# Attention and two MLPs on one core: the second MLP's two products in plain float32 instead of three split products

**Profiler page.** One profiled execution on the slowest core, in us unless ns is written; L12 is line 12 of the kernel. 1 busy time (PEld: TensorE's weight loads), 2 busy tenths in 40 slices (PEclk: granted clock), 3 DMA queues, 4 the chain that ended last, 5 costly groups with the idle time before them and its releaser, 6 DMA issues.

```text
span 742.6 us, 12743 instructions
## 1 busy us (share of the span) xinstructions
PE 732.0 (99%) x4790; PEld 670.0 (90%) x4790; DVE 346.2 (47%) x782; ACT 289.8 (39%) x639; POOL 220.7 (30%) x192
## 2 busy tenths in 40 slices
PE   9979999999999999999999999999999999999998
PEld 7868988898889999999999999999988888888886
DVE  4627666766672213302212122124566565665653
ACT  5328787778783222312212223124223322222321
POOL 4935999999960693000000000000000000000000
PEclk9999999999999999999999999999999999999999
DMA  8699678777730256000000000004100000000001
GB/s 254 192 224 275 163 190 210 174 189 191 188 102 1 81 183 246 2 1 0 0 0 0 0 0 0 0 1 147 80 15 14 28 17 26 28 14 28 14 29 43
DMA packets 27787, 62.21 MB, mean 84 GB/s; under 512 B 5360, under 2 KB 13552, under 8 KB 27248
## 3 DMA queue, kind: packets, MB, share of 16 engines
q1 hardware_dynamic: 27760, 61.86, 29.7%
HBM read 45.38 MB, written 11.75 MB: 77 GB/s over the span
## 4 chain that ended last, share of the span: by engine, by line
PE 91%; DMA 3%; ACT 2%; POOL 1%; SPq 1%; issue 1%; DVE 1%; DVEq 0%; ACTq 0%; POOLq 0%
PE ps L699 27%; PE ps L762 13%; PE ps L817 13%; PE ps L791 13%; PE ps L624 6%; PE ps L656 5%; PE ps L598 3%; PE ps L599 2%; PE ps L800 2%; DMA kraw<-kT 1%; PE ps L669 1%; ACT prob L875 1%; PE ps L549 1%; PE ps L607 1%; PE ps L606 1%; PE ps L677 1%
## 5 line engine op out<-in xcount | busy, mean ns | idle before, releaser
L523 POOL TENSOR_TENSOR st<-st,mhalf 128x1 f32<-128x1 f32 x18 | 9.9, 551 | 433.0 <-DVE st L1205 433.0
L699 PE MATMUL ps<-x_hi,wa_hi 128*128 128x384 f32 x384 | 128.7, 335 | 0.4 <-issue 0.4
L699 PE MATMUL ps<-x_hi,wa_lo 128*128 128x384 f32 x384 | 128.3, 334 | 0.0
L699 PE MATMUL ps<-x_lo,wa_hi 128*128 128x384 f32 x384 | 128.3, 334 | 0.0
L1127 DVE TENSOR_TENSOR ab<-a_sb,ps 128x384 f32<-128x384 f32 x48 | 26.6, 554 | 189.6 <-ACT a_sb L908 189.6
L875 ACT ACTIVATE prob<-prob,nmax 128x128 f32<-128x128 f32 (+2 forms) x144 | 82.8, 576 | 30.5 <-DVE nmax L1092 30.4
L699 PEld LDWEIGHTS ps<-x_hi,wa_hi 128*128 128x128 f32 x384 | 72.1, 188 | 0.7 <-issue 0.7
L908 ACT ACTIVATE a_sb<-ps 128x384 f32<-128x384 f32 x48 | 23.6, 492 | 124.9 <-PE ps L699 124.9
L699 PEld LDWEIGHTS ps<-x_lo,wa_hi 128*128 128x128 f32 x384 | 72.1, 188 | 0.0
L699 PEld LDWEIGHTS ps<-x_hi,wa_lo 128*128 128x128 f32 x384 | 72.1, 188 | 0.0
L762 PE MATMUL ps<-ab_hi,wo_lo 128*128 128x384 f32 x192 | 64.2, 334 | 0.0
(11 more groups left out here) (132 smaller groups left out, 1466.4 us busy)
## 6 DMA issues: line engine op xcount, KB each, us to landing
qraw<-qT SPq DMA_DIRECT2D x32, 288.0 KB, 4.3
kraw<-kT SPq DMA_DIRECT2D x32, 288.0 KB, 4.5
kb<-kst SPq DMA_DIRECT2D x16, 288.0 KB
out<-osb SPq DMA_DIRECT2D x18, 256.0 KB, 2.0
vv<-v_main SPq DMA_DIRECT2D x16, 256.0 KB, 4.6
raw<-w SPq DMA_DIRECT2D x8, 512.0 KB, 5.4
gw_dram<-gw_split SPq DMA_DIRECT2D x4, 1024.0 KB, 4.8
w_two<-w3T SPq DMA_DIRECT2D x5, 512.0 KB, 4.6
```

What stands on the lines that cost most here:

```text
L699: mm = e.matmul(o, x[:, f, ws], y[:, k, :], start=(k == 0 and t == 0), stop=(k == KT - 1 and t == 2))
```

**Old kernel.**

- time of the profiled execution / its span: 744.44 us / 742.6 us
- TensorE matmul, busy: 732.0 us (99%), 4790 records
- VectorE, ScalarE, GpSimd, busy: 346.2, 289.8, 220.7 us
- chain that ended last, shares: TensorE 91%, DMA 3%, ScalarE 2%
- its lines: L699 and L762 (first MLP): 27% and 13%
- its lines: L791 (h) and L817 (last product): 13% and 13%
- 530 to 742.6 us: TensorE, VectorE, ScalarE busy: 209.41, 126.32, 58.66 us
- granted TensorE clock, 530 to 742.6 us: 1.00

**Task.**

```python
h = x @ w_in                                  # 2304x512 @ 512x1024
e = np.exp(h - np.max(h, axis=-1, keepdims=True))
sm = e / (np.sum(e, axis=-1, keepdims=True) + 1e-09)
solu = h * sm
mu = np.mean(solu, axis=-1, keepdims=True)
var = np.mean((solu - mu) ** 2, axis=-1, keepdims=True)
ln = (solu - mu) / np.sqrt(var + 1e-06) * g_ln
return (ln @ w_out).astype(np.float32)        # 2304x1024 @ 1024x512
```

**Patch.** The second MLP is taken in float32 without splits. h is computed as two column tiles of 64 tokens for each block and half; the last product is one product of 128x128 by 128x512 for each block. The splits of w_in, y, z and w_out go, with their buffers and semaphores; w_in and the scaled w_out are held once, y and the transposed z are each copied once by ScalarE. GpSimd scales w_out in place, the store to DRAM is half as large, and w_in is loaded earlier. h of the first two row tiles stands earlier in TensorE's order (before, and behind the first, of the last four products of the first MLP). Attention and the first MLP are as before.

```diff
             def h_rows(n):
-                e.wait_ge(ylo_ready, n + 1)
+                e.wait_ge(y_ready, n + 1)
                 since(e, solu_ready, n)
                 for k in range(KT):
-                    e.wait_ge(wilo_ready, k + 1)
+                    if isinstance(n, int) and n == 0:
+                        e.wait_ge(wi_loaded[k], 16)
                     for half in range(2):
                         cols = slice(512 * half, 512 * half + 512)
-                        for t, (x, y) in enumerate(((y_hi, wb_hi), (y_hi, wb_lo), (y_lo, wb_hi))):
-                            mm = e.matmul(ps[:, half, :], x[:, k, :], y[:, k, cols],
-                                          start=(k == 0 and t == 0), stop=(k == KT - 1 and t == 2))
+                        for c in range(2):
+                            mm = e.matmul(ps[64 * c:64 * c + 64, half, :], y[:, k, 64 * c:64 * c + 64],
+                                          wi[:, k, cols], start=(k == 0), stop=(k == KT - 1))
                 mm.then_inc(h_ready, 1)
...
                     ws = slice(512 * (f % 2), 512 * (f % 2) + 512)
-                    for t, (x, y) in enumerate(((hi, wb_hi), (hi, wb_lo), (lo, wb_hi))):
-                        mm = e.matmul(ps[:, 4 + buf, :], x[:, f, :], y[:, NWI + f // 2, ws],
-                                      start=(f == 0 and t == 0), stop=(f == FT - 1 and t == 2))
+                    mm = e.matmul(ps[:, 4 + buf, :], zT[buf][:, f, :], gw[:, f // 2, ws],
+                                  start=(f == 0), stop=(f == FT - 1))
...
-            for m in range(KT):
+            e.wait_ge(ab_ready, FT * TILES - 1)
+            h_rows(0)
+            mlp1_out(TILES - 1, 0)
+            h_rows(1)
+            for m in range(1, KT):
                 mlp1_out(TILES - 1, m)
-                if m == 1:
-                    e.wait_ge(ab_ready, FT * TILES)
-                if m == 1 or m == 2:
-                    h_rows(m - 1)
...
-            def y_split(n):
+            def y_copy(n):
                 since(e, h_ready, n)
-                e.activation(y_hi[:, :, :], xcols(n * P, P), ACT.Copy).then_inc(yhi_ready, 1)
+                e.activation(y[:, :, :], xcols(n * P, P), ACT.Copy).then_inc(y_ready, 1)
...
-            def zt_lo(n, half=None, buf=0):
-                e.wait_ge(zthi_ready, n + 1 + (half or 0))
-                h = slice(0, 2) if half is None else slice(half, half + 1)
-                view = lambda x: x[:, :, :].rearrange("p (h n) m -> p h (n m)", h=2)[:, h, :]
-                e.tensor_tensor(view(zT_lo[buf]), ps[:, 2:4, :][:, h, :], view(zT_hi[buf]).bitcast(f32), ALU.subtract)\
-                    .then_inc(ztlo_ready, 1)
```

More of the change, by code:

```diff
@@ L123, in attention_mlp @@
             wa_lo = sb(ph, "wa_lo", [P, NWA, CHUNK], f32r)
-        wb_hi = sb(ctx, "wb_hi", [P, NWI + NWG, CHUNK], f32r)
-        wb_lo = sb(ctx, "wb_lo", [P, NWI + NWG, CHUNK], f32r)
+        with ExitStack() as ph:
+            gw = sb(ph, "gw", [P, NWG, CHUNK])
+            ex = sb(ph, "ex", [P, F])
+            solu = sb(ph, "solu", [P, F])
+            z = sb(ph, "z", [P, F])
+            y = sb(ph, "y", [P, KT, P])
+            zT = [sb(ph, f"zT{i}", [P, FT, P]) for i in range(2)]
+            osb = sb(ph, "osb", [P, DM])
+            hneg = sb(ph, "hneg", [P, 1])
+            hsum = sb(ph, "hsum", [P, 1])
+            bst = sb(ph, "bst", [P, 2, 6])
+            st = sb(ph, "st", [P, 8])
+        sb(ctx, "weights", [P, 2 * NWA, CHUNK])
         with ExitStack() as ph:
@@ L162, in attention_mlp @@
             wo_lo = sb(ph, "wo_lo", [P, NWO, CHUNK], f32r)
[L163 to L182, removed]
+            wi = sb(ph, "wi", [P, NWI, CHUNK])
         s_loaded = sem("s_loaded")
@@ L207, in attention_mlp @@
         raw_loaded = sems("raw_loaded", RAWS)
-        gw_scaled, whi_ready, wlo_ready = sem("gw_scaled"), sem("whi_ready"), sem("wlo_ready")
+        whi_ready, wlo_ready = sem("whi_ready"), sem("wlo_ready")
         gw_stored, gw_loaded = sems("gw_stored", 2), sems("gw_loaded", NWG)
-        wi_loaded, wihi_ready, wilo_ready = sems("wi_loaded", NWI), sem("wihi_ready"), sem("wilo_ready")
+        wi_loaded = sems("wi_loaded", NWI)
         xhi_ready, xlo_ready = sem("xhi_ready"), sem("xlo_ready")
@@ L214, in attention_mlp @@
         x2_mm, x2_ready = sem("x2_mm"), sem("x2_ready")
-        yhi_ready, ylo_ready, h_ready = sem("yhi_ready"), sem("ylo_ready"), sem("h_ready")
+        y_ready, h_ready = sem("y_ready"), sem("h_ready")
         hneg_ready, e_ready, solu_ready = sem("hneg_ready"), sem("e_ready"), sem("solu_ready")
         ln_step, var_ready, std_ready = sem("ln_step"), sem("var_ready"), sem("std_ready")
-        z_ready, zt_mm, zthi_ready, ztlo_ready = sem("z_ready"), sem("zt_mm"), sem("zthi_ready"), sem("ztlo_ready")
+        z_ready, zt_mm, zt_ready = sem("z_ready"), sem("zt_mm"), sem("zt_ready")
         out_mm, out_copied, stored = sem("out_mm"), sem("out_copied"), sem("stored")
@@ L362, in store_gw @@
                 e.wait_ge(wlo_ready, NWA + NWO + m + 1)
[L363 to L367, removed]
+                e.dma_start(gw_dram[m], raw[:, m % RAWS, :]).then_inc(gw_stored[m % 2], 16)
+            e.wait_ge(x_ready, PAIRS)
             for m in range(NWG):
+                if m >= RAWS:
+                    e.wait_ge(gw_stored[m % 2], 16 * (m // 2))
                 load_raw(NWA + NWO + m)
-                if m > 0:
+                if m % 2 == 1:
                     store_gw(m - 1)
-            store_gw(NWG - 1)
+                    store_gw(m)
+            for c in range(NWI):
+                e.dma_start(wi[:, c, :], w_in[c * P:(c + 1) * P, :]).then_inc(wi_loaded[c], 16)
             for par in range(2):
                 e.wait_ge(gw_stored[par], 16 * (NWG // 2))
-            for c in range(NWI):
-                e.dma_start(wi_raw[:, c, :], w_in[c * P:(c + 1) * P, :]).then_inc(wi_loaded[c], 16)
             e.wait_ge(ab_mm, FT * TILES)
             for m in range(NWG):
-                load_gw(m)
+                e.dma_start(gw[:, m, :], gw_dram[m]).then_inc(gw_loaded[m], 16)
             with e.Fori(0, ROWS) as n:
@@ L466, in _, with split_wo @@
             prep(0, 0, 0)
-            def split_w(n):
+            def split_wo(n):
                 e.wait_ge(raw_loaded[n % RAWS], 16 * (n // RAWS + 1))
                 r = raw[:, n % RAWS:n % RAWS + 1, :]
[L472 to L481, removed]
+                hi, lo = wo_hi[:, n - NWA:n - NWA + 1, :], wo_lo[:, n - NWA:n - NWA + 1, :]
                 e.tensor_scalar(hi, r, 1.0, 1.0, ALU.mult, ALU.mult).then_inc(whi_ready, 1)
@@ L484, in split_w, with scale_gw @@
                 e.tensor_tensor(lo, r, hi.bitcast(f32), ALU.subtract).then_inc(wlo_ready, 1)
+            def scale_gw(m):
+                n = NWA + NWO + m
+                e.wait_ge(raw_loaded[n % RAWS], 16 * (n // RAWS + 1))
+                halves = raw[:, n % RAWS, :].rearrange("p (h n) -> p h n", h=2)
+                gains = g_sb[:, 2 * m:2 * m + 2, :].broadcast_to([P, 2, CHUNK // 2])
+                e.tensor_tensor(halves, halves, gains, ALU.mult).then_inc(wlo_ready, 1)
             def split_half(h):
@@ L514, in _ @@
             for n in range(NWA, NWA + NWO):
-                split_w(n)
+                split_wo(n)
             e.wait_ge(g_loaded, 16)
-            for n in range(NWA + NWO, NCH):
-                split_w(n)
+            for m in range(NWG):
+                scale_gw(m)
             def root(n):
@@ L797, in z_turn @@
                 e.wait_ge(z_ready, n + 1 + (half or 0))
-                since(e, ztlo_ready, n)
+                since(e, zt_ready, n)
                 for f in range(FT) if half is None else range(4 * half, 4 * half + 4):
@@ L804, in out_rows @@
             def out_rows(n, fs=range(FT), buf=0, halves=False):
-                hi, lo = zT_hi[buf], zT_lo[buf]
                 if fs[0] == 0:
-                    e.wait_ge(ztlo_ready, n + 1)
+                    e.wait_ge(zt_ready, n + 1)
                     if buf == 0:
@@ L811, in out_rows @@
                     if halves and f == FT // 2:
-                        e.wait_ge(ztlo_ready, n + 2)
+                        e.wait_ge(zt_ready, n + 2)
                     if f % 2 == 0:
-                        e.wait_ge(gw_loaded[f // 2], 32)
+                        e.wait_ge(gw_loaded[f // 2], 16)
                     ws = slice(512 * (f % 2), 512 * (f % 2) + 512)
-                    for t, (x, y) in enumerate(((hi, wb_hi), (hi, wb_lo), (lo, wb_hi))):
-                        mm = e.matmul(ps[:, 4 + buf, :], x[:, f, :], y[:, NWI + f // 2, ws],
-                                      start=(f == 0 and t == 0), stop=(f == FT - 1 and t == 2))
+                    mm = e.matmul(ps[:, 4 + buf, :], zT[buf][:, f, :], gw[:, f // 2, ws],
+                                  start=(f == 0), stop=(f == FT - 1))
                 if fs[-1] == FT - 1:
@@ L946, in _ @@
             mlp1_hidden(0, 4)
-            def split_wi(c):
```

(39 more changed lines are left out.)

**Outcome.** The kernel now needs 7.9% more time.

The changed kernel takes 802.7 us (median of three runs, 800.93 to 804.55) against 744.47 us: a ratio of 1.0786, 95% interval 1.0737 to 1.0834. It is slower by 58 us. The profiled execution has a span of 800.6 us.

What follows compares the result with a forecast made beforehand. TensorE was taken to bound the row-tile stage: h and the last product add 3.0 us to each of 18 row tiles, 54 us, less perhaps 1 us at the stage's start and end. Forecast 797 us, between 786 and 807.

Steps and rivals of the forecast that it cites:

- The main cause: Second MLP's row tiles on TensorE: a plain float32 product is four times as dear, against three split products before.
- The price was read from another stage: Attention's value product: two records per matmul, about 0.88 ns a column, twice what split products pay.
- That column tiles overlap: Value product: 16 records of 128 columns take 0.93 us, 58 ns each, half of 128 times 0.88.
- The work saved elsewhere: Splits lost by ScalarE, VectorE and GpSimd, and the earlier weight loads, are off the row-tile path.
- The row tile: Second MLP: h and last product each 6.95 us, from 5.44 and 5.46; 3.0 us more in each of 18.
- the start of the stage: Second MLP: its start and end together win back perhaps 1 us.
- The strongest way to the other side: Float32 records of 512 columns take 227 ns, both products 3.6 us; end 65 us earlier, near 679; faster 0.05.

**Why the prediction was right.**

The prediction was 797 us in a range of 786 to 807, with slower at 0.94. The kernel took 802.7 us.

The main cause, as forecast: a plain float32 product of 512 columns is dearer on TensorE than the three split products that it replaces, and TensorE has no idle time in this stage to hide it. One float32 matmul runs as two records (a record is one instruction as executed), and each of them streams a column in 0.84 ns (429 ns for 512), where a record of the split products needs 0.44 ns (227 ns for 512). Two records at 429 ns are 858 ns; three at 227 ns are 681 ns. That is 0.177 us more for each of 8 products, about 1.4 us. The chain has 1.41 us more for the last product of each row tile and 1.58 for h, which pays about 0.15 more for its column tiles; with another 0.15 us at the transposes behind h it makes 3.14 us a row tile, 56.5 us of the 58. The granted clock was 1.00 in the stage before and after, so that the longer records are not a lower clock. When only the last product was put back to three split ones, the kernel took 779.18 us, and the chain showed 5.49 instead of 6.87 us for it.

*The price was read from another stage.* The prediction took it from the attention's value product, the one plain float32 product of the kernel before: two records for each matmul, and records 56 ns longer for 64 more columns, 0.88 ns a column. The mechanism held for records of four times the columns: they take 0.84. That the sum came so near is partly luck. The pace in the same rows, 58 and 34 ns a record with two tiles side by side, gives 24 ns for 64 columns, 0.75 ns a column for one tile; the prediction summed with 0.85, between the two, without saying why, and for h it chose 6.95 us between the 6.5 and 7.4 that it had worked out. The Trainium skill states, on the page FP8 and Floating Point Precision, section TensorE Precision Notes, that true float32 takes four passes through the array; the trace agrees, with two records of 429 ns, 858 together, against one of 227, 3.8 times as much.

*That column tiles overlap.* The prediction read it from the pace of the value product and took h at the price of full blocks of 128 tokens. With h computed in full blocks in place of two column tiles of 64 the kernel took 797.43 us, and half the records took 6.87 us instead of 7.02. So the tiles neither double the price nor lower it. The Trainium skill's page TensorEngine Tiling (Array Packing), section Key Properties, says that different tiles can load weights and multiply in parallel; the 32 records of 64, in nearly the time of 16 of 128, bear that out.

*That the weight loads hide.* The prediction did not say so, but its sum needs it: 429 ns is also about what 227 ns of columns and an uncovered weight load of 190 ns would make. With 256 columns at a time in the last product, so twice the loads for the same columns, it took 6.91 instead of 6.87 us, so that the loads are not in the 429 ns.

*The work saved elsewhere.* VectorE's and GpSimd's splits were called off the path. They fell by 38 and 14 us of busy time, and nothing of that shows in the span: the longer row tiles and the wait below account for all of it.

*The terms that were off.* The middle of the forecast is 5.7 us too low. The row tile was taken as 3.0 us longer and is 3.14 longer: 0.08 too much for the last product, 0.07 too little for h, and the 0.15 at the transposes not seen at all; together 2.5 us over 18 tiles. The errors of the two products cancel. And the start of the stage was said to win back 1 us, because h stands earlier and its weights come sooner; instead it lost 2.3 us. h of the first row tile needs a copy that ScalarE makes only after its work for the first MLP's last hidden block; before, two products of the first MLP, 8.3 us together, stood ahead of that h in TensorE's order and covered it. With one of them, 4.2 us, put ahead of it again, the gap left the trace, and from the second tile of the first MLP to the end the kernel was 2.4 us shorter; its median, 801.76 us, is only 0.9 lower, within the spread of the runs.

The strongest way to the other side, float32 records at the pace of the split ones, would have given 679 us; the records of 429 ns rule it out.

**What to carry to other kernels.**

Where TensorE sets the end, compare products by records times the time of one, not by their number in the program: here three split products cost 681 ns and one float32 product 858 ns for the same 512 columns, and what the splits cost the other engines was free. The price of an operation that a change brings in may already stand in another stage of the same trace, at another size; two sizes of it give the cost of a column, here as a range (0.75 by the pace, 0.88 by the records' length) that held the measured 0.84. And a step that is moved ahead in one engine's order has to be checked against the orders of the engines that feed it.

**What the runs showed of the hardware that was not expected.**

Going over from full blocks to column tiles of 64 and back costs about 0.30 us in a row tile, twice 0.15. The trace shows at both places that the weights for the first matmul of the other shape are not loaded ahead, where with full blocks throughout they are loaded 0.43 us ahead; whether that is all of the 0.15 us, no run shows.

The wait of 2.3 us at the start of the second MLP stands in four profiles here, and what followed it differed. The h that follows took 7.09 us in the changed kernel (7.11 us with h in full blocks) and 8.78 us in the kernel with 256 columns at a time, at the same instructions. The stretches of that h (start and end, its length, busy time of each engine; the third number from the end is the granted clock, then the share of the DMA engines and GB/s), first of the changed kernel, then of the one with 256 columns:

```profile
512.10:519.20 7.10, 7.06 (x33) 2.69 (x33) 0.01 (x1) 0.00 (x0) 0.00 (x0) 1.00 0.64 259
```

```profile
512.80:521.60 8.80, 8.78 (x33) 3.23 (x33) 0.00 (x0) 0.00 (x0) 0.00 (x0) 0.81 0.52 209
```

Cut finer, the second stretch is partly at the lower level of the clock (0.50, 1.2 GHz) and then at the higher (1.00, 2.4 GHz):

```profile
514.00:515.00 1.00, 1.00 (x4) 0.30 (x2) 0.00 (x0) 0.00 (x0) 0.00 (x0) 0.50 1.02 401
517.00:518.00 1.00, 1.00 (x7) 0.37 (x5) 0.00 (x0) 0.00 (x0) 0.00 (x0) 1.00 0.30 119
```

In the kernel with the last product split again the same h took 8.77 us at 0.81 as well. So a wait of 2.3 us cost 2.3 us in two profiles and 4.0 in two others; what decides between them, these runs do not show.
